# Block-causal attention and two feed-forward layers in fp16 pairs on one core: the fifth query tile scored as a block diagonal, and turns of a unit matrix in TensorE's early waits

## What was changed

Three things change.

1. **The fifth tile's scores.** Two new buffers `d_hi` and `d_lo` (128 x 4 pairs x 2 x 64, fp16) are set to zero by DVE at the start. For a fifth tile `q_high` writes the 64 queries of head 0 to partitions 0 to 63 and the first 64 columns, those of head 1 to partitions 64 to 127 and the other 64 columns (two ACT instructions in place of one), and `q_low` does the same (two DVE instructions in place of one on POOL). Weights of 128x128 with zeros off the diagonal of blocks then give both heads' scores by one matmul on the whole array: a unit of the fifth tile has 6 matmuls (three terms over 512 keys, three over 64) in place of 12. Other tiles' scores stay in quarters.
2. **Turns of the unit matrix.** A step kind `warm` on PE issues `WARM[n]` transposes of `ident` against `ident` into bank 4, whose content nobody reads then: 33, 17, 2, 13, 9, 2, 3 and 10 before the first `solu_in`, and 5, 12, 3, 26 and 3 between the first group's `turn_ln` steps.
3. **All of `TIMES` is new**, and with it the order on each engine.

```diff
+def q_parts(a):
+
+    return a + 1 + (a + 1) // 5
...
+WARM = (33, 17, 2, 13, 9, 2, 3, 10, 5, 12, 3, 26, 3)
+WARM_EARLY = 8
...
+        d_hi, d_lo = sb("d_hi", [P, PAIRS, 2, BLOCK], F16), sb("d_lo", [P, PAIRS, 2, BLOCK], F16)
...
+        def wait_queries(eng, a):
+
+            if a % 5 == 4:
+                eng.wait_ge(d_lo_done, 2 * (a // 5 + 1))
+            else:
+                eng.wait_ge(q_lo_done, a + 1 - a // 5)
...
-                wait(sp, q_lo_done, a - 1)
+                if a >= 2:
+                    wait_queries(sp, a - 2)
...
-                if kind == "q_low":
+                if kind == "q_low" and of[0] % 5 < 4:
                     q_low(*of)
...
+                if tile == 4:
+                    for lo, hi in ((0, 512), (512, SEQ)):
+                        for term, (qq, kk) in enumerate(((d_hi, k_hi), (d_lo, k_hi), (d_hi, k_lo))):
+                            mm = pe.matmul(scores[:, lo:hi], qq[:, p].rearrange("r h n -> r (h n)"), kk[:, p, lo:hi],
+                                           start=(term == 0), stop=(term == 2))
+                    mm.then_inc(s_done, 1)
+                    return
...
+            def warm(n):
+                if n == WARM_EARLY:
+                    pe.wait_ge(a_done, 1)
+                for _ in range(WARM[n]):
+                    pe.transpose(banks[:, BA, 0:P], ident[:], ident[:])
...
+            def q_low_fifth(a):
+                wait(dve, s_done, subs(4 * (a - 4)) if a > 4 else 0)
+                raw = q_raw[:, a % 2, 0:PAIRS * BLOCK].rearrange("r (p n) -> r p n", p=PAIRS)
+                for h in range(2):
+                    rows = slice(DH * h, DH * (h + 1))
+                    dve.wait_ge(q_hi_done, q_parts(a) - 1 + h)
+                    dve.tensor_tensor(d_lo[rows, :, h], raw[rows], d_hi[rows, :, h], ALU.subtract).then_inc(d_lo_done, 1)
...
+            dve.memset(d_hi[:], 0.0).then_inc(const_dve, 1)
+            dve.memset(d_lo[:], 0.0).then_inc(const_dve, 1)
...
+                if a % 5 == 4:
+                    wait(act, s_done, subs(4 * (a - 4)) if a > 4 else 0)
+                    act.wait_ge(const_dve, 3)
+                    raw = q_raw[:, z, 0:n].rearrange("r (p n) -> r p n", p=PAIRS)
+                    for h in range(2):
+                        rows = slice(DH * h, DH * (h + 1))
+                        act.activation(d_hi[rows, :, h], raw[rows], ACT.Copy).then_inc(q_hi_done, 1)
```

More of the change, by code:

```diff
@@ L160 @@
 STEPS = {
+    "warm": [(n,) for n in range(13)],
     "score": [(u,) for u in N_ALL],
@@ L285 @@
-    "x_low": (1821, 3030, 6403, 9882, 13166, 14822, 17916, 22856, 26357, 30317, 33702, 37426, 42091, 44634, 47318,
-        50101, 54496, 58140, 63298, 66177),
-    "load_q": (948, 2465, 2369, 4992, 5400, 9592, 13511, 16160, 19282, 22588, 27369, 31205, 33089, 37422, 40213,
-        45658, 48579, 48723),
+    "warm": (620, 908, 985, 1046, 1365, 1387, 1582, 1736, 4078, 4262, 4474, 4535, 5215),
+    "score": (620, 652, 908, 954, 1387, 1491, 1848, 1922, 2411, 3011, 3433, 3786, 4349, 5045, 5864, 6607, 7367, 9576,
[5 rows of a table added]
@@ new lines @@
+    "turn": (985, 1046, 1365, 1582, 1987, 2195, 2474, 2699, 3074, 3496, 3848, 4078, 4262, 4474, 4892, 5346, 5630,
[8 rows of a table added]
+    "high": (1274, 1351, 1604, 1707, 2158, 2295, 2511, 2727, 3309, 3549, 3742, 4132, 4251, 4695, 5017, 5390, 5723,
[8 rows of a table added]
+    "low": (1318, 1394, 1688, 1753, 2239, 2362, 2668, 2904, 3392, 3682, 4004, 4215, 4400, 4835, 5202, 5447, 5856,
[8 rows of a table added]
+    "value": (1556, 1652, 1736, 1831, 2369, 2657, 2891, 2978, 3945, 4936, 4995, 5804, 6685, 6768, 9650, 9726, 12249,
[5 rows of a table added]
+    "x_high": (1870, 3033, 6131, 9815, 13764, 15034, 17604, 21366, 25736, 29674, 32877, 37129, 41017, 43661, 47811,
+        49504, 53328, 57210, 61534, 65308),
@@ L289 @@
+    "x_low": (1934, 3100, 6259, 9879, 13807, 15101, 17797, 21747, 25889, 30105, 33232, 37485, 41157, 43842, 47857,
+        49572, 54411, 57475, 62660, 65510),
+    "load_q": (948, 2009, 2869, 5735, 7023, 9399, 13230, 15298, 19275, 18118, 25874, 28076, 33166, 39177, 39129,
+        42875, 45988, 47772),
     "q_first": (545,),
-    "q_high": (1211, 1994, 3840, 4201, 7550, 12273, 13530, 19086, 20632, 26458, 29440, 31141, 35298, 40092, 44542,
-        48016, 48516, 52318, 58527),
-    "q_low": (1294, 2129, 3910, 5329, 7620, 12655, 16035, 19157, 22517, 27244, 29921, 32929, 36017, 40142, 44612,
-        48087, 48586, 52389, 59494),
+    "q_high": (1212, 2013, 2832, 6066, 7757, 12474, 14137, 16031, 16211, 23503, 27881, 32615, 37673, 38987, 42679,
+        44803, 47250, 52600, 55167),
@@ L294 @@
+    "q_low": (1294, 2129, 3195, 6933, 7827, 13105, 15172, 19150, 18026, 23574, 27950, 32686, 37744, 39037, 42749,
+        44874, 47647, 54325, 56870),
     "k_first": (387, 607),
[L295 to L299 removed]
@@ new lines @@
+    "w_high": (937, 1117, 1382, 1919, 2383, 4780, 5417, 5542, 5832, 6180, 6534, 6938, 7032, 7442, 7535, 8041, 8188,
+        8527, 8719, 9067),
+    "w_low": (1047, 1429, 2122, 2431, 4870, 5066, 5485, 5674, 6143, 6496, 7010, 7133, 7264, 7651, 8185, 8533, 8648,
+        8843, 8967, 9215),
+    "w2_split": (9373, 9920, 10375, 11044),
+    "solu_in": (2066, 2240, 2527, 2761, 3127, 3303, 3527, 3656, 9144, 9317, 9447, 9792, 9975, 10104, 10307, 10437,
[6 rows of a table added]
+    "softmax_exp": (3082, 4022, 10108, 10739, 17773, 18591, 25936, 26696, 33653, 34613, 41514, 42916, 49976, 50745,
+        57459, 58277, 65495, 66197),
@@ L688, in score @@
                 by_block = in_quarters(u) and in_quarters(u - 1)
-                n = queries(tile) // len(blocks)
                 for i in range(len(blocks)):
@@ L694, in score @@
                         wait(pe, exp_done, subs(u - 1 if u < EARLY else u) if u else 0)
-                for group in ([range(len(blocks))] if in_quarters(u) else [[i] for i in range(len(blocks))]):
-                    for lo, hi in [(0, 512)] + [(512, SEQ)] * (tile == 4):
-                        for term, (qq, kk) in enumerate(((q_hi, k_hi), (q_lo, k_hi), (q_hi, k_lo))):
-                            for i in group:
-                                last = min(width(blocks[i]), hi)
-                                for h in range(2):
-                                    rows, c = slice(DH * h, DH * (h + 1)), row_half(u, i, h)
-                                    at = s_place(u, i)
-                                    mm = pe.matmul(scores[BLOCK * c:BLOCK * (c + 1), at + lo:at + last],
-                                                   qq[rows, z, queries(tile) * p + n * i:queries(tile) * p + n * (i + 1)],
-                                                   kk[rows, p, lo:last], start=(term == 0), stop=(term == 2),
-                                                   skip_group_check=True)
+                if tile == 4:
[5 more added lines that the diff above has]
+                    return
@@ new lines, in score @@
+                for group in ([range(len(blocks))] if in_quarters(u) else [[i] for i in range(len(blocks))]):
+                    for term, (qq, kk) in enumerate(((q_hi, k_hi), (q_lo, k_hi), (q_hi, k_lo))):
+                        for i in group:
+                            for h in range(2):
+                                rows, c = slice(DH * h, DH * (h + 1)), row_half(u, i, h)
+                                at = s_place(u, i)
+                                mm = pe.matmul(scores[BLOCK * c:BLOCK * (c + 1), at:at + width(blocks[i])],
+                                               qq[rows, z, P * p + BLOCK * i:P * p + BLOCK * (i + 1)],
+                                               kk[rows, p, 0:width(blocks[i])], start=(term == 0), stop=(term == 2),
+                                               skip_group_check=True)
@@ L984, in _ @@
             dve.memset(v_raw[64:P, :, 4], 0.0).then_inc(const_dve, 1)
+            dve.memset(d_hi[:], 0.0).then_inc(const_dve, 1)
+            dve.memset(d_lo[:], 0.0).then_inc(const_dve, 1)
             for kind, *of in PLAN:
+                if kind == "q_low" and of[0] % 5 == 4:
+                    q_low_fifth(*of)
                 if kind == "q_first":
@@ L1024, in q_high @@
                 act.wait_ge(q_in[z], 16 * (a // 2 + 1))
-                wait(act, s_done, subs(4 * (a - 1)) if a > 1 else 0)
-                act.activation(q_hi[:, z, 0:n], q_raw[:, z, 0:n], ACT.Copy).then_inc(q_hi_done, 1)
+                if a % 5 == 4:
+                    wait(act, s_done, subs(4 * (a - 4)) if a > 4 else 0)
+                    act.wait_ge(const_dve, 3)
+                    raw = q_raw[:, z, 0:n].rearrange("r (p n) -> r p n", p=PAIRS)
+                    for h in range(2):
+                        rows = slice(DH * h, DH * (h + 1))
+                        act.activation(d_hi[rows, :, h], raw[rows], ACT.Copy).then_inc(q_hi_done, 1)
+                else:
+                    wait(act, s_done, subs(4 * (a - 1)) if a > 1 else 0)
```

(1 more changed line is left out.)

114 lines of the change are left out of this document (51 added, 63 removed), and 204 rows, old and new, of the table TIMES.

## The computation

```python
# attention: q, k, v are (4 batches, 8 heads, 576 positions, 64), scale 1/8
mask = block_i >= block_j                    # blocks of 64 positions
attn = softmax(where(mask, scale * q @ k.T, -1e9))
x = (attn @ v)                               # -> (2304 tokens, 512)
# first layer: softmax-weighted linear unit with a layer norm
h = x @ w_in                                 # 512 -> 1024
solu = h * softmax(h)
ln = (solu - mean) / sqrt(var + 1e-6) * g_ln
x2 = ln @ w_out                              # 1024 -> 512
# second layer
h = x2 @ w_in2                               # 512 -> 2048
out = (h * tanh(softplus(h))) @ w_out2       # 2048 -> 512
```

## The kernel as it stood

| | |
|---|---|
| median of 3 runs | 757.01 us |
| profiled execution | 755.96 us |
| its span, first to last instruction | 754.2 us |
| PE busy | 730.6 us, 97% |
| DVE busy | 365.4 us, 48% |
| ACT busy | 367.0 us, 49% |
| POOL busy | 158.2 us, 21% |
| chain that ended last: PE / DVE | 92% / 5% |

### Its profile

One profiled execution on the slowest core, in us unless ns is written; L12 is line 12 of the kernel. 1 busy time (PEld: TensorE's weight loads), 2 busy tenths in 40 slices (PEclk: granted clock), 3 DMA queues, 4 the chain that ended last, 5 costly groups with the idle time before them and its releaser, 6 DMA issues.

```text
span 754.2 us, 16392 instructions
## 1 busy us (share of the span) xinstructions
PE 730.6 (97%) x6880; PEld 502.4 (67%) x6880; DVE 365.4 (48%) x777; ACT 367.0 (49%) x822; POOL 158.2 (21%) x257
## 2 busy tenths in 40 slices
PE   4879999999999999999999999999999999999998
PEld 3448955677577856685578657774678567856773
DVE  4898888433752456324633375335533553243120
ACT  4878854355534454354535554464444543443140
POOL 4542356520111022220211013411110111000000
PEclk9989999999999999999999999999999999999999
DMA  8337331200000011020000001110000000000000
GB/s 298 119 96 251 105 100 63 92 8 16 15 2 29 11 36 48 19 95 2 1 29 16 15 1 61 33 36 1 2 16 2 15 1 16 2 15 15 1 15 28
DMA packets 16120, 32.50 MB, mean 43 GB/s; under 512 B 1968, under 2 KB 5552, under 8 KB 16048
## 3 DMA queue, kind: packets, MB, share of 16 engines
q1 hardware_dynamic: 16048, 31.47, 12.7%
HBM read 26.74 MB, written 4.72 MB: 42 GB/s over the span
## 4 chain that ended last, share of the span: by engine, by line
PE 92%; DVE 5%; ACT 1%; issue 1%; DMA 1%; POOL 0%; SPq 0%; ACTq 0%; DVEq 0%
PE banks L810 25%; PE banks L829 24%; PE banks L791 13%; PE banks L767 11%; PE banks L718 6%; PE banks L704 6%; PE banks L743 5%; PE banks L780 2%; DVE pT_lo L895 1%; DMA solu<-va 1%; DVE stat L927 1%; DVE solu L936 0%; ACT prob L1035 0%; DVE k_hi L857 0%; ACT pT_hi L1045 0%
## 5 line engine op out<-in xcount | busy, mean ns | idle before, releaser
L810 PE MATMUL banks<-x2T_hi,WH 128*128 128x256 f16 x576 | 157.1, 273 | 0.0
L810 PE MATMUL banks<-x2T_lo,WH 128*128 128x256 f16 x576 | 157.0, 273 | 0.0
L810 PE MATMUL banks<-x2T_hi,WL 128*128 128x256 f16 x576 | 157.0, 273 | 0.0
L618 POOL TENSOR_SCALAR prob<-prob,rinv 128x64 f32<-128x64 f32 (+8 forms) x144 | 77.5, 550 | 344.9 <-DVE rinv L889 344.9
L1045 ACT ACTIVATE pT_hi<-banks 128x512 f16<-128x512 f32 (+2 forms) x128 | 64.3, 502 | 133.4 <-PE banks L718 113.2
L895 DVE TENSOR_TENSOR pT_lo<-banks,pT_hi 128x512 f16<-128x512 f32 (+2 forms) x128 | 72.9, 570 | 103.4 <-ACT pT_hi L1045 102.7
L829 PE MATMUL banks<-WH,gT_hi 128*128 128x512 f16 x288 | 109.3, 380 | 0.0
L829 PE MATMUL banks<-WH,gT_lo 128*128 128x512 f16 x288 | 109.2, 379 | 0.0
L829 PE MATMUL banks<-WL,gT_hi 128*128 128x512 f16 x288 | 109.2, 379 | 0.0
L1035 ACT ACTIVATE prob<-banks,nmax 128x64 f32<-128x64 f32 (+8 forms) x144 | 74.9, 525 | 57.6 <-DVE nmax L883 34.1
L980 DVE SCALAR_TENSOR_TENSOR gT_lo<-gbuf,gT_hi 128x512 f16<-128x512 f32 x72 | 52.1, 731 | 103.6 <-ACT gT_hi L1118 103.4
(11 more groups left out here) (90 smaller groups left out, 1217.9 us busy)
## 6 DMA issues: line engine op xcount, KB each, us to landing
w_raw<-w SPq DMA_DIRECT2D x12, 512.0 KB, 5.1
out<-osb SPq DMA_DIRECT2D x18, 256.0 KB, 2.0
q_raw<-q SPq DMA_DIRECT2D x16, 256.0 KB, 3.0
k_raw<-k SPq DMA_DIRECT2D x12, 288.0 KB, 3.4
v_raw<-va SPq DMA_DIRECT2D x12, 256.0 KB, 2.6
ln_raw<-w SPq DMA_DIRECT2D x6, 512.0 KB, 3.9
own_raw<-w SPq DMA_DIRECT2D x4, 512.0 KB, 3.7
solu<-w SPq DMA_DIRECT2D x2, 512.0 KB, 4.1
```

What stands on the lines that cost most here:

```text
L618: pool.tensor_scalar(of, of, rinv[:, u % 2, i:i + 1], S_X, ALU.mult, ALU.mult).then_inc(norm_done, 1)
L810: mm = pe.matmul(banks[:, MI_BANK[n % 2], G * j:G * (j + 1)], w2i(b, c, m), (x2T_hi, x2T_lo)[a][:, c], start=(c == 0 and i == 0), stop=(c ...
```

## A guess before measuring

PE bounds the kernel from 60 us on; before that it idles, with DVE the limit towards `solu_out`. Terms -2.0 - 3.2 - 0.5 = -5.7 us from 755.96 give 750.3, as a median 751.3; range 747.5 to 756.3.

## On the chip

Change in run time: -1.4%.

The changed kernel took 746.14 us (median of 4 runs, 746.11 to 746.35) against 756.98 us (755.41 to 757.7) of the kernel before on the same chip: a ratio of 0.986 with a 95% interval of 0.9843 to 0.9877, or 10.8 us less. The profiled execution took 746.14 us and its span is 744.0 us, 10.2 less than the 754.2 before.

What follows compares the result with a forecast made beforehand.

Steps and rivals of the forecast that it cites:

- Part 1: The fifth tile's scores on PE: fewer changes of array mode, -2.7 us, against dearer matmuls, +0.7; sum -2.0 us.
- the kinship with the value matmuls: Price guess for a 64-key matmul from value matmuls in halves: 0.018 us each, 0.036 a pair; 0.055 was taken.
- the turn's 0.11: Upper guess for a 64-key matmul's price, from a float32 128x128 transpose: 0.11 us, making the fifth tile's scores +0.6 us.
- Parts 2 and 3: Start up to the first `solu_out`: `solu_in` 2.1 us earlier, `solu_out` at 53.9 against 57.1, -3.2 us in all.
- the clock has no such pause to fall in: At `turn_ln0`, with `norm_ln0` moved ahead: PE waits 0.3 us in place of 3.6, so the clock stays up.
- Part 4: New order beyond 60 us: the 1.72 us wait before 125.12 may go or another appear; -0.5 us, bounds -2 and +2.
- the low bounds of all parts: Largest gains allowed: -3.2 us for the fifth tile's scores, -5.0 for the start, -2 for the order beyond 60 us.
- The 1.05 us added for the median: The kernel before's median lay 1.05 us above its profiled execution, so the 750.3 forecast became 751.3 for a median.
- the rival of 9%: Turns at the start don't raise PE's clock, so `solu_in` comes up to 9 us later; total about 758; 9%.
- The new matmuls don't wait for weights: Denies the rival that the fifth tile's 64-key matmuls wait for weights, 0.11 us each; total 753.9; 13%.
- The start's gain isn't given back: Denies the rival that PE, 3 us earlier, waits for DVE's splits in 60:120; total 753.5, or 755; 17%.
- The last rival: The wait before 125.12 us goes in full and the start gains 4.5 us; total 748.5; 15%.

Runs made afterwards that it cites:

- the two experiments above: The kernel before with POOL's third instruction for weight pieces 20 to 23 replaced by a memset: ratio 0.9974; the kernel before with one key split moved later: 0.9968.

## Afterwards

### Why the prediction was right or wrong

**Part 1, form: -2.0 forecast, -3.0 measured; the term that was mis-sized.** The changes of mode were counted well (29 fewer forecast, 28 counted behind `solu_out`) and nothing speaks against their price of 0.093: the form is worth 2.9 us on the new order with turns, by the counts 3.2. The price of a 64-key matmul was too high. I had taken 0.055; it is 0.029 (105.13 to 105.21 in three steps). The lower bound of the kinship with the value matmuls, 0.036 for a pair, was nearer, and the turn's 0.11 was misleading: it swaps float32 weights. The Trainium skill ("TensorE: Matmul & The Clock Gate", section "LDWEIGHTS (loading the stationary operand)") gives 107 ns for 128 columns. The rows here show 0.10 us for each load, which agrees, but 29 ns from one such matmul to the next: the loads overlap, so a load's length is not its price. The prediction said that no row showed such a load in fp16; the trace of the kernel before has them, at 190.21 us for one, 0.10 us long.

**Parts 2 and 3, start: -3.2 forecast, -3.1 measured; right in the sum, by a way that was right only with the turns.** The clock rose at 6.33 us, within the 4.5 to 7 that was written, after nothing but turns. `norm_ln1` ended at 50.2 (50.0 forecast), `solu_out` came at 54.0 (53.9). `solu_in` was 1.2 us later than the 20.2 forecast and `turn_ln0` at 40.85, not 39.6. But the sentence "the clock has no such pause to fall in" gave the credit to the order. The run without the late turns fell to 0.50 twice and had its `solu_out` at 56.3: the late turns, which I had entered as covered and neutral, are worth 2.1 us. And form and turns on the old order reach the same 54.0, like with like. A part of this agreement is luck: the same kernel profiled again had its `solu_out` at 54.8.

**Part 4, the rest of the new order: -0.5 forecast with bounds of 2, -4.5 measured; the step that failed.** I had read one wait behind 60 us, though the list had two (the 4.4 us of `turn_ln` in the earlier trace rows hold 0.8 us that lie before 133.43), from a list that shows only long ones, and taken the new order for a shuffle that "may lose the wait or make another". The distances between PE's starts have 5.9 us of idle in the kernel before: 1.88 at 123, 0.94 at 132, and some 45 small ones up to 0.2 each. After, 1.4 are left. The order by itself brings it to 2.1 (and 4.3 us of time), and one moved key split brings 2.4 us. The bounds were wrong too: they were taken around the one wait of the list, not from what stood idle in all. With the low bounds of all parts (-3.2, -5.0 and -2) the sum would have been 746.8, still above the 746.14 measured.

**The parts are not independent, and the sum of parts alone misses it.** Alone, form, turns and order bring 0.6, 3.2 and 4.3 us, together 8.1; all three bring 10.8. The pairs say which two need each other: form and turns bring 3.9 where the parts add to 3.8, turns and order 8.0 where they add to 7.5, but form and order 7.6 where they add to 4.9. The form brings 0.6 on the old order and 2.9 on the new one with turns. On the old order PE was held by the times at which DVE delivered, and work taken off PE was partly waited for (idle distance 9.1 in place of 5.9); on the new order it is 1.4 with the form and 1.5 without, and PE's work counts in full. The forecast had entered the -2.0 in full on the old order's evidence, which by itself would have been wrong. The time came out below the forecast because part 4 did more than was entered.

**Added up.** The misses of part 4 (-4.0) and part 1 (-1.0) make -5.0; the start is 0.1 the other way, the span fell 0.4 less than the parts sum to, and 2.1 us in place of 1.76 lie around it. That is the 4.1 us between the 750.3 forecast for a profiled execution and its 746.14. The 1.05 us added for the median was the chance of one execution: after the change the profiled execution is the median.

**The rivals.** The turns raise the clock (the rival of 9% is refuted; it had the sign wrong). The new matmuls don't wait for weights. The start's gain isn't given back: -3.1 by 54 us is followed by 7.1 more. The last rival (748.5: the wait goes in full and the start gains 4.5) named the right side and was right on the wait, but the start gained only 3.1; it was still 2.4 us short.

### What to carry to other kernels

Before a new order is valued, count the idle distance of the busiest engine over its whole stream, by pairs of like instructions, and not only the waits that a list names; that sum bounds what an order can gain in a stretch where this engine is the limit. A saving on the busiest engine counts in full only where those who feed it are ahead; look at who delivers last. Work that does nothing is worth its time when it lies in a wait and keeps or raises the granted clock for a stretch that is bound by that engine, and worth nothing beyond that point: 18 fewer early turns changed nothing.

### What the runs showed of the hardware that was not expected

- **Turns alone raise TensorE's clock from 1.2 to 2.4 GHz.** From 1.52 us PE ran only float32 transposes of 128x128: the first ones start 0.213 us apart, the last ones 0.109, the step at 6.33 us. In the other executions with turns at the start it lies between 4.48 and 7.65; with 25 turns in place of 33 it came at 7.42, in the scores behind them. The column of the granted clock is 1.00 from the start, so it is the distance that shows it. Two windows of the changed kernel, counting only the turns of L865 (columns: length, busy PE, busy PEld, granted clock, DMA):

```profile
2.00:4.00 2.00, 2.00 (x12) 2.00 (x11) 1.00 0.87 278
6.40:7.40 1.00, 1.00 (x12) 1.00 (x10) 1.00 0.86 337
```

  Twelve turns in 2 us become twelve in 1 us. The Trainium skill ("TensorE: Matmul & The Clock Gate", "Part 4: PE-mode transpose") says that the full clock doesn't engage for transposes; the runs say otherwise, and they decide.
- **A whole-array matmul with 128x128 fp16 weights and 64 moving columns costs 0.029 us** from start to start at full clock, though its weight load lasts 0.10; that is less than a third of a change of array mode (0.093 us).
- **Waits of the same length may or may not cost the clock.** The wait of 2.08 us at 125.14 in the form alone was followed by 3.2 us at half clock; one of 2.09 us at 121.85 in form and turns, ahead of the same instruction, was not: the 512-column matmuls behind it start 0.21 apart. Even one kernel differs from execution to execution: four of the five of form and turns have a mean granted clock of 1.00 and 752.12 to 752.56 us, the fifth has 0.997 and 754.38. What decides it stays open. It makes such a wait worth removing twice.
- **A DVE instruction on 128x1 can last 2.1 us** beside a POOL weight split. DVE's instructions that took over 0.2 us more than their usual length add up to some 12 us over in the kernel before and 7.8 after, and each of them overlaps one of POOL. What decides which instruction is caught was not tried apart from the two experiments above.
